# Two passes, the high part first, in both products of a feed-forward step

**Trace summary.** One profiled execution on the slowest core, in us unless ns is written; L12 is line 12 of the kernel. 1 busy time (PEld: TensorE's weight loads), 2 busy tenths in 40 slices (PEclk: granted clock), 3 DMA queues, 4 the chain that ended last, 5 costly groups with the idle time before them and its releaser, 6 DMA issues.

```text
span 1551.9 us, 20652 instructions
## 1 busy us (share of the span) xinstructions
PE 1504.4 (97%) x7564; PEld 1239.2 (80%) x7564; DVE 928.6 (60%) x1351; ACT 444.9 (29%) x780; POOL 271.0 (17%) x282
## 2 busy tenths in 40 slices
PE   6979999999999999999999999999999999999999
PEld 4757777868787778787878888878898889888987
DVE  6768788787887877878863233442542534525423
ACT  3322232232322322223223232322222322323221
POOL 3868978420000000000000002002002001020000
PEclk9989999999999999999999999999999999999999
DMA  7854665542221312222211010464555475546532
GB/s 224 247 153 142 199 221 172 181 130 54 65 80 49 96 38 80 68 51 92 55 43 55 1 46 37 151 223 174 186 234 209 153 281 197 210 177 264 214 124 107
DMA packets 102060, 212.65 MB, mean 137 GB/s; under 512 B 44656, under 2 KB 48752, under 8 KB 102000
## 3 DMA queue, kind: packets, MB, share of 16 engines
q1 hardware_dynamic: 93552, 178.28, 33.8%
q0 software_dynamic: 8448, 33.56, 6.5%
HBM read 162.53 MB, written 49.28 MB: 136 GB/s over the span
## 4 chain that ended last, share of the span: by engine, by line
PE 85%; DVE 9%; issue 2%; ACT 2%; DMA 1%; SPq 0%; DVEq 0%; ACTq 0%
PE ps L578 45%; PE ps L726 23%; PE ps L747 13%; DVE att L1076 2%; PE ps L603 2%; PE ps L631 1%; ACT fr L825 1%; DVE fr L1103 1%; PE ps L590 1%; DVE g L1095 1%; DVE att L1039 1%; DVE att L1048 1%; DVE fr L1090 1%; DMA io<-x_scratch 1%; DVE att L1036 0%
## 5 line engine op out<-in xcount | busy, mean ns | idle before, releaser
L578 PE MATMUL ps<-fr 128*128 128x512 f32 x3648 | 862.5, 393 | 16.6 <-DVE fr L1090 7.9
L578 PEld LDWEIGHTS ps<-fr 128*128 128x128 f32 x3648 | 676.8, 188 | 174.5 <-issue 16.1
L726 PE MATMUL ps<-fr 128*128 128x448 f32 (+1 forms) x1680 | 352.9, 370 | 2.0 <-issue 2.0
L726 PEld LDWEIGHTS ps<-fr 128*128 128x128 f32 x1680 | 315.2, 188 | 37.2 <-issue 3.2
L747 PE MATMUL ps<-fr 128*128 128x512 f32 x864 | 199.4, 389 | 0.0
L373 POOL TENSOR_TENSOR att<-fr 128x896 f32<-128x896 f32 (+1 forms) x5 | 10.9, 2173 | 1018.5 <-DMA fr<-y_scratch 1018.5
L747 PEld LDWEIGHTS ps<-fr 128*128 128x128 f32 x864 | 162.2, 188 | 33.1
L1090 DVE TENSOR_TENSOR fr<-g,fr 128x512 fp32r<-128x512 f32 x144 | 110.2, 766 | 101.1 <-ACT fr L825 101.1
L1095 DVE TENSOR_TENSOR g<-g,ps 128x512 f32<-128x512 f32 x144 | 98.4, 683 | 117.6 <-ACT g L825 116.4
L825 ACT ACTIVATE att<-ps 128x448 f32<-128x448 f32 (+4 forms) x226 | 100.5, 460 | 218.7 <-PE ps L726 133.2
L825 ACT ACTIVATE fr<-g 128x512 fp32r<-128x512 f32 x144 | 91.0, 632 | 251.5 <-DVE g L1095 249.4
(11 more groups left out here) (68 smaller groups left out, 871.5 us busy)
## 6 DMA issues: line engine op xcount, KB each, us to landing
fr<-w_w_sums_scratch SPq DMA_DIRECT2D x80, 896.0 KB, 5.7
fr<-w_w_out_split_scratch SPq DMA_DIRECT2D x40, 512.0 KB, 8.2
w_w_sums_scratch<-fr POOLq DMA_DIRECT2D x16, 896.0 KB, 4.6
att<-in_k SPq DMA_DIRECT2D x32, 288.0 KB
att<-in_v SPq DMA_DIRECT2D x32, 288.0 KB
att<-in_q SPq DMA_DIRECT2D x64, 144.0 KB
x_scratch<-att SPq DMA_DIRECT2D x32, 288.0 KB, 2.1
io<-x_scratch SPq DMA_DIRECT2D x9, 1024.0 KB, 5.4
```

Source lines behind the costliest of these rows:

```text
L578: last = pe.matmul(dst, s_, m_, start=start and j == 0 and e == 0, stop=stop and j == len(terms) - 1 and e == 2)
L726: done = pe.matmul(dst, st, mv, start=i < 3 and j == 0 and e == 0, stop=j == 1 and e == 2, skip_group_check=True)
```

**Timings so far.**

| what | value |
|---|---|
| time, median of 3 runs | 1552.37 us |
| profiled execution, its own time | 1553.55 us |
| span of its profile | 1551.9 us |
| TensorE matmul busy | 1504.4 us (97%) |
| VectorE busy | 928.6 us (60%) |
| ScalarE busy | 444.9 us (29%) |
| matmuls of line 578 (x3648) | 862.5 us busy |
| chain that ended last: TensorE, VectorE, issue | 85%, 9%, 2% |

**Task.**

```python
# pooled attention: q, k, v are (8, 8, 576, 64); keys and values are averaged in groups of 8
k_p = k.reshape(B, H, Sp, 8, D).mean(axis=3);  v_p = v.reshape(B, H, Sp, 8, D).mean(axis=3)
attn = softmax(scale * q @ k_p^T) @ v_p              # Sp = 72
x = attn.transpose(0, 2, 1, 3).reshape(4608, 512)
# first feed-forward: w_in 512 x 2048, w_out 2048 x 512
h = x @ w_in;  g = maximum(0.01 * h, h);  x = g @ w_out
# second feed-forward: w1, w2 512 x 1024, w3 1024 x 1024, w_out 1024 x 512
out = ((x @ w1) * (x @ w2)) @ w3 @ w_out
```

**Patch.** Both products of a step run in two passes. The first pass does the eight matmuls with the high part of the moving operand (`act_h`, `g_h`); the second does the four with the low part (`act_l`, `g_l`), and the wait for the low part stands ahead of that pass. At the last step of a tile, the values' product (`pv`) stands between the two passes of `second`. On VectorE, at the tile's last two steps, the transposes of the probabilities and the copy of the values' product stand between the maximum and the low half of g; on ScalarE the copy of the values' product stands behind `step` at a tile's last step.

```diff
             def first(s, slot, tile):
+                dst = ps[:, FIRST + slot % 2, :]
                 for kt in range(KT):
                     if slot == 0:
                         pe.wait_ge(high_ready, KT * tile + kt + 1)
+                    cols = slice(kt * P, (kt + 1) * P)
+                    for r in range(2):
+                        pe.matmul(dst, slots[:, slot, 0, r, cols], act_h[:, kt, :], start=kt == 0 and r == 0, stop=False)
+                for kt in range(KT):
+                    if slot == 0:
                         pe.wait_ge(low_ready, KT * tile + kt + 1)
-                    cols = slice(kt * P, (kt + 1) * P)
-                    last = high_low([(slots[:, slot, 0, 0, cols], slots[:, slot, 0, 1, cols],
-                                      act_h[:, kt, :], act_l[:, kt, :])],
-                                    ps[:, FIRST + slot % 2, :], kt == 0, kt == KT - 1)
+                    last = pe.matmul(dst, slots[:, slot, 0, 0, kt * P:(kt + 1) * P], act_l[:, kt, :], start=False,
+                                     stop=kt == KT - 1)
                 last.then_inc(first_done, 1)

-            def second(s, slot, tile):
+            def second(s, slot, tile, between=None):
                 pe.wait_ge(g_high, s + 1)
+                for m in range(KT):
+                    if slot == 0 and m < 2:
+                        pe.wait_ge((out_act, out_dve)[m], 2 * tile + BASE)
+                    for r in range(2):
+                        pe.matmul(ps[:, m, :], slots[:, slot, 1, r, m * P:(m + 1) * P], g_h[:, slot % 2, :],
+                                  start=slot == 0 and r == 0, stop=False, skip_group_check=True)
+                if between:
+                    between()
                 pe.wait_ge(g_low, s + (BASE + 1))
                 for m in range(KT):
-                    if slot == 0 and m < 2:
-                        pe.wait_ge((out_act, out_dve)[m], 2 * tile + BASE)
-                    cols = slice(m * P, (m + 1) * P)
-                    last = high_low([(slots[:, slot, 1, 0, cols], slots[:, slot, 1, 1, cols],
-                                      g_h[:, slot % 2, :], g_l[:, slot % 2, :])],
-                                    ps[:, m, :], slot == 0, slot == STEPS - 1)
+                    last = pe.matmul(ps[:, m, :], slots[:, slot, 1, 0, m * P:(m + 1) * P], g_l[:, slot % 2, :], start=False,
+                                     stop=slot == STEPS - 1, skip_group_check=True)
...
             # TensorE, tile(): after the first product of the next step
-                    if attend and f % 4 in BETWEEN:
-                        stages[BETWEEN[f % 4]]()
-                    second(s, f, t)
+                    between = stages[BETWEEN[f % 4]] if attend and f % 4 in BETWEEN else None
+                    if between and f + 1 < STEPS:
+                        between()
+                    second(s, f, t, between if f + 1 == STEPS else None)
...
             # ScalarE, tile()
-                    if attend and j == 3:
+                    if attend and j == 3 and f < STEPS - 1:
                         copy_x(n)
                     step(s + 1, (f + 1) % 2, LEAK)
+                    if attend and f == STEPS - 1:
+                        copy_x(n)
...
-            def leaky(s, b):
+            def leaky(s, b, between=None):
                 dve.wait_ge(a_copied, s + 1)
                 dve.tensor_tensor(g[:, b, :], g[:, b, :], ps[:, FIRST + b, :], ALU.max).then_inc(g_ready, 1)
+                if between:
+                    between()
                 low_of_g(s, b)
...
             # VectorE, tile()
-                    if attend and j == 2:
+                    if attend and j == 2 and f < STEPS - 2:
                         turn_probs(n, 1)
-                    if attend and j == 3:
+                    if attend and j == 3 and f < STEPS - 1:
                         copy_x(n)
-                    leaky(s + 1, (f + 1) % 2)
+                    between = {STEPS - 2: lambda: turn_probs(n, 1), STEPS - 1: lambda: copy_x(n)}
+                    leaky(s + 1, (f + 1) % 2, between.get(f) if attend else None)
```

More of the change, by code:

```diff
@@ L674, in first @@
                         pe.wait_ge(high_ready, KT * tile + kt + 1)
+                    cols = slice(kt * P, (kt + 1) * P)
[3 more added lines that the diff above has]
+                    if slot == 0:
                         pe.wait_ge(low_ready, KT * tile + kt + 1)
-                    cols = slice(kt * P, (kt + 1) * P)
-                    last = high_low([(slots[:, slot, 0, 0, cols], slots[:, slot, 0, 1, cols],
-                                      act_h[:, kt, :], act_l[:, kt, :])],
-                                    ps[:, FIRST + slot % 2, :], kt == 0, kt == KT - 1)
+                    last = pe.matmul(dst, slots[:, slot, 0, 0, kt * P:(kt + 1) * P], act_l[:, kt, :], start=False,
+                                     stop=kt == KT - 1)
                 last.then_inc(first_done, 1)
-            def second(s, slot, tile):
+            def second(s, slot, tile, between=None):
                 pe.wait_ge(g_high, s + 1)
-                pe.wait_ge(g_low, s + (BASE + 1))
                 for m in range(KT):
@@ L689, in second @@
                         pe.wait_ge((out_act, out_dve)[m], 2 * tile + BASE)
-                    cols = slice(m * P, (m + 1) * P)
-                    last = high_low([(slots[:, slot, 1, 0, cols], slots[:, slot, 1, 1, cols],
-                                      g_h[:, slot % 2, :], g_l[:, slot % 2, :])],
-                                    ps[:, m, :], slot == 0, slot == STEPS - 1)
+                    for r in range(2):
[3 more added lines that the diff above has]
+                    between()
+                pe.wait_ge(g_low, s + (BASE + 1))
+                for m in range(KT):
+                    last = pe.matmul(ps[:, m, :], slots[:, slot, 1, 0, m * P:(m + 1) * P], g_l[:, slot % 2, :], start=False,
+                                     stop=slot == STEPS - 1, skip_group_check=True)
                     if slot == STEPS - 1 and m < KT - 1:
```

**After the run.** The kernel needs nearly the same time, 0.33% more.

| | before | after |
|---|---|---|
| median time | 1558.17 us (1551.39 to 1565.15, 22 runs) | 1562.97 us (1555.96 to 1570.32, 22 runs) |
| ratio to before, 95% interval | | 1.0033 (1.0018 to 1.0048) |
| span of the profiled execution | 1551.9 us | 1566.3 us |
| second stage, from its first product of rows to the end of the span | 512.5 us | 520.1 us |

In these runs the change made the kernel slower by about a third of a per cent, some 5 us. The kernel before, timed beside it in 22 runs, stands at 1558.17 us and not at the 1552.37 us of its first three runs; only the ratio tells what the change did. The second stage's time is the span less the start of its first product of rows (1039.39 and 1046.19 us).

What follows compares the result with a forecast made beforehand. TensorE was taken to bound the feed-forward stage. From 1552.4 us, six tile ends (2 us gained to 1 lost) and perhaps 1 us at the first tile took about 1: 1551.5 us, 8 times in 10 between 1546 and 1557.

Steps and rivals of the forecast that it cites:

- The number of matmuls stays the same: Whole kernel: the change reorders the matmuls without adding or removing any; no size given.
- the tile ends: Six tile ends with attention: each between 0.3 us gained and 0.2 lost, together between 2 us gained and 1 lost.
- the start: At the first tile, the early start of the high passes may give another 1 us.
- the level on which the sum stands: The time of the kernel before, 1552.4 us, from which the forecast gain was taken.
- the sum: Whole kernel: 1552.4 us less about 1, giving 1551.5 us.
- the two waits at a tile's end: TensorE's waits for g's low half (0.92 us) and transposed probabilities (about 0.5): both covered, about 8 us at stake over six ends.
- the new wait: Next query-and-key transposes wait for the values' product's copies: second product ends some 1.4 us sooner, TensorE then waits that much.
- The rival that the new order of weights and banks costs time at each matmul: 3456 matmuls at 2.5 ns more each: 8.6 us, kernel at 1561 us; slower by over 0.5% had chance 0.10.

Runs made afterwards that it cites:

- 13 instructions fewer: TensorE's program at 5060 instructions for 5073: kernel before with the first product alone in two passes, ratio 1.0006; changed kernel with idle waits added, 0.9969.
- all five kernels and series with the new second product: Against the kernel before: change (1.0033, again 1.0009), change with first product's old order (0.9991), change without tile-end moves (1.0014), change with idle waits (0.9969).
- the two with the old one: Kernel before with the first product alone in two passes, ratio 1.0006; kernel before with redundant waits for the high half of g taken out, 1.0035.
- the kernels with a part of the change: Change with first product's old order, 0.9991; change without tile-end moves, 1.0014; kernel before with only the first product in two passes, 1.0006.

**Why the prediction was wrong.**

**The cause of the loss.** The change makes TensorE's program shorter by 58 instructions (5073 to 5015), since a second wait ahead of a matmul needs an instruction of its own: the trace of the kernel before has 45 semaphore instructions at the second product's two waits for g, and that of the changed kernel none, since in two passes each of these waits has a matmul of its own. All of them stand ahead of the second feed-forward stage, so the fetches of the instruction stream, packets of 16 KB, reach a different point of that stage. It has a cycle of about 53 us, and 18 or 19 packets fall into 480 us of it, about two for a cycle, so they keep nearly the same place from half to half. Before, one fell just as the burst began that loads weights; now it falls in the middle. In the half compared, the transfer of weights for which TensorE waits landed 7.0 us behind its issue in place of 5.5, and TensorE went on 0.09 us behind the landing. It waited 0.4 to 1.1 us there in eight of ten halves, 6.1 us in all. The stage took 519.8 and 520.1 us in two traces, for 512.5. Two edits that leave the work alone show the cause: 45 instructions of idle waits added to the changed kernel brought the stage to 513.3 us and the kernel to 0.9969 of the time before (0.9943 to 0.9994), and 45 instructions of waits taken out of the old kernel brought its stage to 517.5 us and the kernel to 1.0035 (1.0009 to 1.0062). Within the traces the wait follows the packet from burst to burst: it is there in all 40 bursts into which a packet of 16 KB falls, and in 3 of the 24 others, each of these three with a packet of 8 KB.

The Trainium skill ("Runtime: NRT & Kernel Launch", section "Instruction fetch mechanics") says that the instruction memory is refilled in blocks of 16 KiB, 256 instructions, by a DMA queue of its own, and calls the cost mostly hidden. The trace agrees on the size (39 packets of queue 8 make 0.64 MB); the cost was hidden from TensorE's fetching, but not from the transfers beside it.

**What stays open.** That a packet in the burst makes the transfers land late is shown; how it does so is not. That it holds up one of 16 DMA engines, and with it the landing of the whole transfer, was argued; no row tells the engines apart, and the transfer landed 1.5 us later while the packet's own record is 1.06 us. The Trainium skill ("DMA: Bandwidth & Descriptors", sections "Queues, rings and completion order" and "Why a DMA increments its semaphore by 16 and not by 1") says that a copy is split over up to 16 rings, one on each engine, and that only the full count of 16 means that all data landed; no run here shows that alone. It is open, too, why 13 instructions fewer left the packet ahead of the burst in most halves and 45 fewer moved it some 8 us.

**The steps that failed.** The prediction said "The number of matmuls stays the same" and had terms for the tile ends and the start alone. It gave the second stage, which the change doesn't touch, no term, and asked neither for the length of TensorE's program nor for its fetches. That term was 5 to 8 us lost (519.8 and 520.1 for 512.5 and 514.4), and it turned a gain into a loss. The second step that failed is the level on which the sum stands, told below.

**What was right.** The prediction said that the two waits at a tile's end, 0.92 us for the low half and 0.39 to 0.5 for the probabilities, would go, and that TensorE would then wait for ScalarE's copy ahead of the query-and-key transposes, so that a tile end gains at most 0.3 us or loses 0.2. The waits did go, 0.86 us of waiting came in their place, and a tile took 101.97 us for 102.15: 0.18 gained. The chain through VectorE and ScalarE was read rightly; the new wait was put at 1.4 us, in part since the sum took 0.69 us for ScalarE's rounding, which took 0.63.

**What was mis-sized.** The whole gain of the change, without the shifted fetches, seems larger than the 1 us of the sum: with the idle waits added, the changed kernel was 0.31% faster than before (0.06 to 0.57%), about 5 us, though the interval reaches down to 1 us. An estimate from each ratio, less the second stage's difference in one trace, gives the same: 2.5 to 7.7 us gained elsewhere in all five kernels and series with the new second product, and between 1.0 gained and 0.5 lost in the two with the old one. Against the gain stand the 0.35% that the shift alone cost the old kernel. The two nearly cancel, and the changed kernel came out at 1.0033 (1.0018 to 1.0048) in one series and at 1.0009 (0.9988 to 1.0030) in another. The steady tile ends give about 1 us of the gain. The last three tiles took 0.7 us less. The second tile, from its first transposes to those of the next, took 104.5 and 102.4 us in the two traces of the change, 103.4 with the idle waits, and 106.0 before; these are single traces, and the kernels with a part of the change took 105.4 to 106.8. How the rest divides, the traces don't settle, since the granted clock of the early part changes from execution to execution.

**What did not occur.** The rival that the new order of weights and banks costs time at each matmul: four steps with their attention take 25.19 us after and 25.18 before.

**The level.** The prediction stood on 1552.37 us, the median of three runs. Over 22 runs the same kernel has a median of 1558.17 us, which is above the range given (1546 to 1557) before any change; with the gain that was forecast the kernel would still have stood at 1557.3. Of the 11.5 us between 1551.5 and 1562.97, 5.8 are this, 4.8 the difference of the two medians, and 0.9 the gain that was forecast.

**What to carry to other kernels.**

A change also alters how long an engine's instruction stream is, and with it where all later instruction fetches fall. Where a stage far behind the change gets slower by small waits that name no engine, look for packets of the instruction queue in its tightest burst of transfers, see whether the engine goes on as a late transfer lands, and test it by adding idle waits, or taking out redundant ones, ahead of the stage. A stage with so little slack in its loads (0.36 us in the half compared) is the true weak point: loads issued 1 to 2 us earlier might make it indifferent to such shifts (not tried here).

Before a prediction of a few microseconds, ask how far the runs of the kernel before scatter, and work out the wait that replaces a removed one from the next engine's queue; that part of the prediction held here.

**What the runs showed of the hardware.**

One 16 KB packet of instructions, about 1 us of one DMA engine's time, cost TensorE up to 1.08 us when it fell into a burst of 5.7 MB whose load landed only 0.36 us early without it; the load landed 1.5 us later. Waits are instructions in part only: 48 waits taken out made 45 instructions fewer, and 58 added made 45 more.

One program gave different granted clocks in the early part from one execution to the next: from 215 to 235 us, behind the first tile's end, 0.74 in one trace, where eight matmuls took 3.78 us at the lower level, and 1.00 in another, where the same eight took 2.14. At the first tile's end TensorE had waited for VectorE's splits four times, 3.46 us in all, in the one, and once, 0.83 us, in the other.
